# Two PSUM copies per attention head moved from ScalarE to VectorE

**Profile.** The page is one execution under the profiler, slowest core; times in us unless marked ns, Lnnn a source line. Parts: engine busy times, 40 slices in busy tenths (PEclk is TensorE's granted clock), DMA queues, the critical chain, the costliest instruction groups (busy, mean ns, idle before and its releaser), DMA issues.

```text
span 848.1 us, 13736 instructions
## 1 busy us (share of the span) xinstructions
PE 806.5 (95%) x4370; PEld 677.9 (80%) x4371; DVE 434.6 (51%) x765; ACT 398.1 (47%) x787; POOL 348.4 (41%) x343
## 2 busy tenths in 40 slices
PE   7999999999999966999999999999999999999994
PEld 4788888888888845888888888877888888888883
DVE  4777777777777885222212212235445444554542
ACT  4888888888888836332222223222223322332222
POOL 6335554355542107878857857774000100010001
PEclk9999999999999987999999999999999999999998
DMA  4334423323210227599959859674000100010001
GB/s 107 107 113 153 112 96 96 105 75 99 77 46 19 75 95 261 210 329 353 309 198 320 274 198 348 247 257 139 2 1 1 49 1 1 0 50 1 1 0 50
DMA packets 45428, 105.43 MB, mean 124 GB/s; under 512 B 5200, under 2 KB 12880, under 8 KB 44368
## 3 DMA queue, kind: packets, MB, share of 16 engines
q1 hardware_dynamic: 29584, 60.92, 22.2%
q0 software_dynamic: 15808, 44.04, 15.6%
HBM read 92.37 MB, written 6.29 MB: 116 GB/s over the span
## 4 chain that ended last, share of the span: by engine, by line
PE 83%; ACT 8%; issue 5%; DVE 3%; POOL 1%; ACTq 0%; DVEq 0%; POOLq 0%
PE ps L1473 15%; PE ps L1460 15%; PE ps L1420 12%; PE ps L1400 12%; PE ps L1227 6%; PE ps L1213 3%; PE ps L1243 3%; PE ps L1214 3%; PE ps L1241 3%; ACT qk_t L592 2%; PE ps L1168 2%; PE ps L1410 2%; ACT prob L603 2%; ACT p_t L629 2%; PE ps L1255 2%
## 5 line engine op out<-in xcount | busy, mean ns | idle before, releaser
L394 POOL TENSOR_TENSOR weights<-raw_w,weights 128x2048 fp32r<-128x2048 f32 x34 | 157.2, 4626 | 49.6 <-DMA weights<-in_moe_w 35.0
L1473 PE MATMUL ps<-weights,g_t 128*128 128x512 f32 x576 | 141.2, 394 | 2.5 <-DVE g_t L1134 2.5
L1460 PE MATMUL ps<-y_t,weights 128*128 128x512 f32 x576 | 139.3, 391 | 0.0
L1473 PEld LDWEIGHTS ps<-weights,g_t 128*128 128x128 f32 x576 | 107.3, 188 | 27.3 <-DVE g_t L1134 4.2
L1460 PEld LDWEIGHTS ps<-y_t,weights 128*128 128x128 f32 x576 | 108.1, 188 | 23.8
L907 DVE TENSOR_TENSOR p_t<-ps,p_t 128x384 fp32r<-128x384 f32 x192 | 99.1, 552 | 44.2 <-ACT p_t L629 42.5
L1400 PE MATMUL ps<-weights,x_t 128*128 x456 | 111.2, 400 | 1.7 <-DVE x_t L1067 1.7
L1420 PE MATMUL ps<-weights,h_t 128*128 x456 | 109.4, 396 | 1.7 <-issue 1.7
L565 POOL DMA_INDIRECT out<-y_sb,order_u x12 | 11.8, 979 | 240.7 <-ACT y_sb L776 238.9
L760 ACT ACTIVATE ps<-g_a,half 128x512 f32<-128x512 f32 x48 | 33.4, 695 | 149.1 <-DVE g_b L1129 149.1
L1400 PEld LDWEIGHTS ps<-weights,x_t 128*128 128x128 f32 x456 | 85.3, 191 | 20.1 <-issue 2.3
(11 more groups left out here) (176 smaller groups left out, 1073.9 us busy)
## 6 DMA issues: line engine op xcount, KB each, us to landing
raw_w<-in_moe_w SPq DMA_DIRECT2D x32, 1024.0 KB, 5.9
weights<-in_moe_w POOLq DMA_DIRECT2D x28, 1024.0 KB, 9.2
qk_t<-qk_t SPq DMA_DIRECT2D x32, 192.0 KB, 2.6
raw_w<-in_moe_w_in SPq DMA_DIRECT2D x4, 1024.0 KB, 6.0
weights<-in_moe_w_in POOLq DMA_DIRECT2D x4, 1024.0 KB, 8.5
raw_w<-in_moe_w_out SPq DMA_DIRECT2D x4, 1024.0 KB, 7.7
weights<-in_moe_w_out POOLq DMA_DIRECT2D x4, 1024.0 KB, 12.3
raw<-in_q SPq DMA_DIRECT2D x16, 192.0 KB, 3.2
```

The source lines that it names most:

```text
L394: pool.tensor_tensor(weights[:, unit % 2, 1, c * CHUNK:(c + 1) * CHUNK], low_chunk(unit, c), high_chunk(unit, c).bitcast(F32), ALU.subtrac ...
L1460: last = mm(ps[:, 4 + n % 2, :], wi[:, a, k, f * P:(f + 1) * P], y_ts[g % 2][:, b, k, :], start=(k == 0 and j == 0), stop=(k == KC - 1 and ...
L1473: last = mm(ps[:, t, :], g_t[:, n % 2, a, t * P:(t + 1) * P], wo[:, b, f, :], start=(f == 0 and j == 0), stop=(f == FC2 - 1 and j == 2))
```

**Timings so far.**

| | before |
|---|---|
| median of the runs | 850.79 us |
| profiled execution | 850.05 us |
| its span | 848.1 us |
| TensorE matmul busy | 806.5 us (95%) |
| VectorE busy | 434.6 us (51%) |
| ScalarE busy | 398.1 us (47%) |
| GpSimd busy | 348.4 us (41%) |
| chain that ended last, by engine | PE 83%, ACT 8%, issue 5%, DVE 3% |
| of it, the one-hot copies (ACT L592) | 2% |

**Task.**

```python
# attention, 2 x 8 heads, 768 tokens, 64 per head, 16 centroids per head
q_assign = argmax(q_n @ c_n.T); k_assign = argmax(k_n @ c_n.T)   # nearest centroid by cosine
mask = q_assign[:, :, :, None] == k_assign[:, :, None, :]
scores = where(mask, scale * q @ k.T, -1e9)
attn = exp(scores - max); attn /= sum + 1e-9
x = (attn @ v).reshape(1536, 512)
# mixture of 8 experts, top 1
out[mask_e] = gate_w * sigmoid(x @ w_output_gate)[:, e] * (relu(x @ w1[e]) @ w2[e])
# last layer
h = x @ w_in; g = h if h >= 1, 0 if h <= -1, (h + 1)**2 / 4 between; out = g @ w_out
```

**Modification.** VectorE takes over the first of the four one-hot blocks (A2, first half) of every head, and the copy of batch 1 of every head from the third on. Two functions are new on VectorE, with a new semaphore `ohq_done`, for which TensorE waits before it writes bank 7 again and before the first scores of a head. ScalarE's `copy_onehot` leaves out the first block when j = 0.

```diff
@@ ScalarE
-                for t, row, scale, bias in ((A2, 64 * j, -1.0, 1.0), (B2, 64 * j + 32, -MASKED, 0.0)):
+                for t, row, scale, bias in ((A2, 64 * j, -1.0, 1.0), (B2, 64 * j + 32, -MASKED, 0.0))[1 - j:]:
...
-                    if s in (2, 3) and ahead >= 2:
+                    if s == 3 and ahead >= 2:
                         copy_operand(h + 2, BATCH_OF[s], u, False)
@@ VectorE
+            def copy_queries_onehot(h, u):
+                dve.wait_ge(oh_tr, h + 1)
+                dve.tensor_scalar(qk_t[D:D + NC, u, A2:A2 + HALF, :].rearrange("p t n -> p (t n)"), x_ps[0:NC, :],
+                                  -1.0, 1.0, ALU.mult, ALU.add).then_inc(ohq_done, 1)
+
+            def copy_second_batch(h, u):
+                dve.wait_ge(s_done, QT * (h - 2) + 2 * HALF)
+                dve.wait_ge(tr_done, 4 * h + 2)
+                t = A1 + HALF
+                dve.tensor_scalar(qk_t[:, u, t:t + HALF, :].rearrange("p t n -> p (t n)"), x_ps, QSCALE, None,
+                                  ALU.mult).then_inc(opa_done, 1)
...
             def attend(h, u, first, ahead):
                 un = 1 - u
                 for s in range(QT):
+                    if s == 1 and ahead >= 1:
+                        copy_queries_onehot(h + 1, un)
+                    if s == 2 and ahead >= 2:
+                        copy_second_batch(h + 2, u)
                     if s == 1 and not first:
                         normalise(h - 1, 1, ahead == 0, isinstance(h, int) and h < 2)
...
             clusters(0)
+            copy_queries_onehot(0, 0)
@@ TensorE
                 if c == 0:
                     pe.wait_ge(oh_done, 2 * (h + 1))
+                    pe.wait_ge(ohq_done, h + 1)
...
+                    if s == 2 and ahead >= 2:
+                        pe.wait_ge(ohq_done, h + 2)
                     if s in (2, 3) and ahead >= 2:
                         operands(h + 2, BATCH_OF[s], {2: (oh_done, 2 * h + 4),
                                                       3: (opa_done, 4 * h + 10)}[s])
```

More of the change, by code:

```diff
@@ L237, in build @@
         cst_done, cand_done, gate_done = sem("cst_done"), sem("cand_done"), sem("gate_done")
-        oh_tr, oh_done = sem("oh_tr"), sem("oh_done")
+        oh_tr, oh_done, ohq_done = sem("oh_tr"), sem("oh_done"), sem("ohq_done")
         s_done, max_done, exp_done = sem("s_done"), sem("max_done"), sem("exp_done")
```

**Predicted.** TensorE sets the pace in the attention heads but stands twice per head for ScalarE's queue. 14 x 0.68 + 1.0 = 10.5 us takes 850.05 to 839.5, plus 0.74 for the median: 840.3 us, range 838.3 to 846.0.

**After the run.** New time over old: 0.9877, so faster.

The changed kernel took 839.88 us (median of 4 runs, 838.71 to 841.64) against 850.64 (4 runs, the three shown ahead and one more): a ratio of 0.9877, 95% interval 0.9865 to 0.9888. The forecast was 840.3, in a range of 838.3 to 846.0. The span of the profiled execution went from 848.1 to 837.6 us.

The account below looks back on a forecast made before the run.

Parts of the forecast that it names:

- Stall A of 0.48 us on the one-hot copies: Each head: TensorE, free at 175.11, starts transposes L1168 only at 175.59, after ScalarE's last one-hot copy; 0.48 us goes.
- Stall B of 0.27 us on the exp: Each head: TensorE, free at 178.45, starts L1227 (step 3) only at 178.72, after ScalarE's exp (h, 5); 0.27 us goes.
- 0.64 to 0.76 us per head, 0.68 taken: Shortening of each of the 14 heads that prepare head h + 2; lower bound 0.64, upper 0.76, 0.68 taken.
- The dead heats: Four handovers between engines in the changed head, arriving within 0.03 us; all won gives 11.6 us in total, all lost 7.3.
- the bound that this copy costs its full time: ScalarE's L584 of the third batch holds L629 for its printed 0.49 us instead of 0.37; then 0.64 per head.
- Head 14 and the prologue, 0.49 each: One L592 fewer on ScalarE before head 14's L1213 and before the prologue's first scores: 0.49 us each, together 1.0.
- The copies at 0.55 us, hidden: VectorE's two new PSUM copies per head take 0.55 us each, 1.1 together, on an engine idle for 4.2.
- The cover before the normalise: VectorE time left between its new one-hot copy and L885 in each head: 0.28 us.
- No cost for the new waits: TensorE's ohq_done waits, before L1168 and the first scores, are met some 1.7 us early; costed at nothing.
- GpSimd holds the copies (slower): Rival: GpSimd's instructions hold VectorE's new tensor_scalar copies in each head; 5.3 us slower, 856; chance of slower 0.05.
- What follows attention keeps the gain: Routing, experts and the last layer start from attention's end, so the 10.5 us gain is kept.
- The total, 840.3 against 839.88 measured: Whole kernel: 850.05 us profiled becomes 839.5; the median shown is 0.74 above the profiled execution, so 840.3.

Follow-up runs that it names:

- the moved reciprocals: The changed kernel with VectorE's reciprocals of a head moved behind the row maximum of step 3; ratio 0.9875 to the kernel before, unaltered changed kernel beside it 0.9873.

**Why the prediction was right, point by point.**

- *Stall A of 0.48 us on the one-hot copies.* Right: 0.49 by the one-hot block alone, and L1185 follows L1261 at once.
- *Stall B of 0.27 us on the exp.* Right: 0.23 by the batch copy alone, and L1245 follows L1185 after 0.33. The profile books it elsewhere: the sum of waits has it on the weight load, as a wait for L907. These are the lines of the kernel before (30 to 340 us) and of the changed one (30 to 330):

```profile
PEld ps L1227 <- DVE p_t L907: 4.9, 14, 0.7
PEld ps L1245 <- DVE p_t L923: 0.8, 2, 0.7
```

  L907 stands behind the copy of batch 1 like the exp, so the batch copy alone doesn't tell the two apart; their ends do. The L907 pair ends at 177.35 + 1.02 = 178.37 and the accumulator read at 178.59, and L1227 starts at 178.72.
- *0.64 to 0.76 us per head, 0.68 taken.* Measured 0.706. The dead heats were won: twelve of the 14 heads gained 0.76 on average. What is missing, 0.05 on the mean, lies in the two that gained 0.27 and 0.48, in which L876 took 1.16 and 0.95 us. L629 of step 3 follows L584 after 0.39, as forecast, so the bound that this copy costs its full time did not come true.
- *Head 14 and the prologue, 0.49 each.* 0.53 and 0.39. With the batch copy alone head 14 and 15 take 33.29 us, as before, and with the one-hot block alone 32.76. Of the prologue there is one undisturbed trace without the change, 12.16; eight with it have 11.75 to 11.77. The other two, one of each kind, have 13.06 and 13.17, with a granted clock of 0.50 from 24 to 26 us.
- *The copies at 0.55 us, hidden.* 0.55 and 0.55. The cover before the normalise is 0.22 instead of 0.28, since the one-hot copy starts 0.03 after the end of the row maximum.
- *No cost for the new waits.* Nothing in TensorE's list shows one, though L1185 of step 2 does wait for one semaphore more than L1168 did, which the prediction denies.
- *GpSimd holds the copies (slower).* It doesn't, and the experiments show what it would have cost. But a small part of this rival was real at another place: L876, held for up to 1.16 us where the shorter head moved it into the weight piece (0.26 in the same head before, and 0.65 at most in any). I had looked at the new instructions alone, not at old ones that shift against GpSimd.
- *What follows attention keeps the gain.* Nearly: 0.65 us went between the routing and the third item of the experts. Up to the first item's L1410 the two traces take the same, 22.06 and 22.00 us from the routing's first matmul; from there to the second item's it is 13.49 instead of 12.78. In that stretch the fourth cast of expert 1's raw weights waits for its transfer 2.71 us instead of 1.98 (the kernel before, then the changed one):

```profile
337.30 1.92 ACT L676 ACTIVATE weights<-raw_w 128x2048 fp32r<-128x2048 f32 x1 [1.98 <-DMA raw_w<-in_moe_w]
326.68 1.92 ACT L676 ACTIVATE weights<-raw_w 128x2048 fp32r<-128x2048 f32 x1 [2.71 <-DMA raw_w<-in_moe_w]
```

  In the second trace of the changed kernel this loss is gone: the cast waits 0.77 and the stretch is 12.64. From the routing's first matmul to that item the eleven profiles have 41.2 to 42.7 us, and both ends belong to kernels with both of VectorE's copies; but the three with one or none have 41.2 to 41.4, and the other eight 42.0 on average, so whether the change has a part in it stays open. The largest value is that of the second trace of the changed kernel. There the first item's L1410 comes after 23.63 us, and the difference shows in TensorE's clock after the idle time of the routing. The table of stretches has it (the seventh number is the granted clock, 0.50 is 1.2 GHz and 1.00 is 2.4 GHz). First the kernel before:

```profile
326.21:328.21 2.00, 2.00 (x5) 1.61 (x6) 1.76 (x8) 0.10 (x1) 1.70 (x2) 0.50 1.02 375
...
329.21:330.21 1.00, 1.00 (x5) 0.77 (x5) 0.96 (x2) 0.00 (x0) 0.69 (x2) 0.89 0.95 266
```

The changed kernel, first trace, then run again:

```profile
317.93:318.93 1.00, 1.00 (x5) 0.80 (x5) 0.96 (x2) 0.00 (x0) 0.70 (x2) 0.95 1.00 315
```

```profile
316.28:317.28 1.00, 1.00 (x4) 0.81 (x3) 0.90 (x4) 0.00 (x0) 0.86 (x1) 0.50 1.06 377
...
319.28:320.28 1.00, 1.00 (x7) 0.80 (x6) 0.55 (x1) 0.48 (x1) 1.00 (x1) 0.66 1.05 412
```

The first matmul of the experts starts at 326.21, 314.93 and 314.28. The full clock comes back some 3 us after it in the first two, more than 5 in the third. So two executions of the same kernel differ by 0.8 us up to the third item, of 840 in all. That is why half a microsecond (the moved reciprocals) can't be told by the time here, only by the trace.
- *The total, 840.3 against 839.88 measured.* The mechanism and its size were right, but that the total agrees to 0.4 us is partly luck: in the profiled executions the start, which the change doesn't touch, gained 0.48 us and what follows attention lost 0.8, and the forecast has neither.

**What to carry to other kernels.**

Read the two starts around a wait, not the sum of waits alone: half a matmul's printed duration was overlap here (0.17 of 0.34 us), and a wait for several semaphores is booked on one. Work taken from an engine pays at the instruction that another engine stands before; the next block of the same work can cost more than the first one gained, if it ends later on its new engine than on the old. When a stage gets shorter, look for old instructions that shift into a neighbour's long ones.

**What the runs showed of the hardware that was not expected.**

- VectorE and GpSimd exclude each other instruction by instruction when VectorE's is a tensor_scalar from SBUF to SBUF in fp32 throughout (6 and 128 elements tried): the longer took 0.23 us alone, up to 1.07 when GpSimd came first, and GpSimd's start put off to the end of VectorE's in the opposite case. The Trainium skill, page SBUF — State Buffer, section Who interferes with whom, calls this an exclusive lock; the rows agree. The one of 384 elements with an fp32r destination and a source repeated by a zero stride, also from SBUF, was never held in 16 heads; which of the three properties frees it was not tried.
- VectorE's copy into the 16 partitions from 64 on doesn't start before the instruction ahead of it, whose output starts at partition 0, has ended (172.84 + 1.01, then 173.89; in the changed kernel 165.47 + 0.95, then 166.45), while the copy of all 128 partitions and the second of two alike start 0.07 us earlier than that end (168.47 + 0.94 of the row maximum, then 169.34; 167.37 + 0.55, then 167.85). The Trainium skill, page VectorE: DVE Perf Modes, section Two Vector instructions with no wait between them, has such a rule for outputs that start in another group of 32 partitions; the trace agrees.
